# A wider tile of small columns, which moves the tiles of x and g in SBUF

### Which function is being tuned?

```python
# q, k, v: 2 batches, 8 heads, 768 positions, head size 64; n_sink = 4, window = 128
scores = np.matmul(q, k.transpose(0, 1, 3, 2)) / np.sqrt(64)
keep = (pos_k < n_sink) | ((rel >= 0) & (rel < window))      # rel = pos_q - pos_k
a = softmax(where(keep, scores, -1e9))
x = np.matmul(a, v)            # rearranged to 1536 tokens x 512
# layer 0, w_in 512 x 2048, w_out 2048 x 512
h = x @ w_in
g = where(h >= 1, h, where(h <= -1, 0, (h + 1) ** 2 / 4))
x = g @ w_out
# layer 1, weights of its own, same sizes
h = x @ w_in
g = where(h > 0, h, exp(min(h, 0)) - 1)
y = g @ w_out
```

### Which lines change?

The tile `small` gets 32 float32 columns (128 bytes) in each partition in place of 17 (68 bytes). Columns 0 to 16 are used as before, the others by nothing. The tiles declared behind it move, so that each tile of x and g begins at a multiple of 256 bytes. No instruction is added or taken away.

```diff
--- before.py
+++ after.py
@@ -105,7 +105,7 @@
         xy = sb("xy", [P, KT, TOK])
         ident = sb("ident", [P, P])
 
-        small = sb("small", [P, IN_FLIGHT * 4 * QB + 1])
+        small = sb("small", [P, 2 * IN_FLIGHT * 4 * QB])
         tops, totals = (small[:, n:n + IN_FLIGHT * 2 * QB].rearrange("p (s h j) -> p s h j", s=IN_FLIGHT, h=2)
                         for n in (0, IN_FLIGHT * 2 * QB))
         top, total = tops[:, 0, :, :], totals[:, 0, :, :]
```

### Where does the old version spend its time?

The page is one execution under the profiler, slowest core; times in us unless marked ns, Lnnn a source line. Parts: engine busy times, 40 slices in busy tenths (PEclk is TensorE's granted clock), DMA queues, the critical chain, the costliest instruction groups (busy, mean ns, idle before and its releaser), DMA issues.

```text
span 655.4 us, 12200 instructions
## 1 busy us (share of the span) xinstructions
PE 635.3 (97%) x4164; PEld 562.6 (86%) x4164; DVE 378.3 (58%) x994; ACT 350.0 (53%) x830; POOL 74.3 (11%) x147
## 2 busy tenths in 40 slices
PE   5789999999999999999999999999999999999997
PEld 3688889999999999999999988888888888888886
DVE  6799968886886788588757863322332222322221
ACT  5687756665665666566656563333443333533333
POOL 4111221320322122123000000000000000000000
PEclk9799999999999999999999999999999999999999
DMA  7674212320322222122044600000100000100001
GB/s 277 188 221 143 69 39 85 91 77 24 100 65 63 62 66 86 38 77 86 25 161 161 188 7 0 1 0 1 49 16 0 0 0 0 64 0 0 0 0 64
DMA packets 15275, 42.48 MB, mean 65 GB/s; under 512 B 2852, under 2 KB 4536, under 8 KB 15248
## 3 DMA queue, kind: packets, MB, share of 16 engines
q0 software_dynamic: 7040, 20.57, 10.7%
q1 hardware_dynamic: 8208, 21.56, 9.8%
HBM read 38.98 MB, written 3.15 MB: 64 GB/s over the span
## 4 chain that ended last, share of the span: by engine, by line
PE 88%; DVE 9%; ACT 1%; issue 1%; DMA 0%; ACTq 0%; SPq 0%; DVEq 0%
PE h_ps L507 13%; PE h_ps L509 13%; PE h_ps L508 13%; PE y_ps L522 10%; PE y_ps L524 9%; PE y_ps L523 9%; PE s_ps L524 3%; PE s_ps L523 3%; PE s_ps L522 3%; PE o_ps L490 3%; PE t_ps L470 2%; DVE wout_lo L840 1%; PE s_ps L461 1%; PE s_ps L460 1%; DVE win_lo L840 1%
## 5 line engine op out<-in xcount | busy, mean ns | idle before, releaser
L507 PE MATMUL h_ps<-x_hi,win_hi 128*128 128x256 f32 (+1 forms) x576 | 186.9, 324 | 0.4
L509 PE MATMUL h_ps<-x_hi,win_lo 128*128 128x256 f32 (+1 forms) x576 | 185.2, 321 | 0.0
L508 PE MATMUL h_ps<-x_lo,win_hi 128*128 128x256 f32 (+1 forms) x576 | 184.2, 320 | 0.0
L522 PE MATMUL y_ps<-g_hi,wout_hi 128*128 128x256 f32 (+1 forms) x480 | 147.1, 306 | 1.7 <-DVE g_lo L853 1.6
L524 PE MATMUL y_ps<-g_hi,wout_lo 128*128 128x256 f32 (+1 forms) x480 | 146.4, 305 | 0.0
L523 PE MATMUL y_ps<-g_lo,wout_hi 128*128 128x256 f32 (+1 forms) x480 | 145.9, 304 | 0.0
L870 DVE SCALAR_TENSOR_TENSOR g_full<-g_full,h_ps 128x512 f32<-128x512 f32 x48 | 33.1, 690 | 156.6 <-ACT g_full L675 156.6
L507 PEld LDWEIGHTS h_ps<-x_hi,win_hi 128*128 128x128 f32 x576 | 108.7, 189 | 10.6 <-DVE g_full L866 1.0
L508 PEld LDWEIGHTS h_ps<-x_lo,win_hi 128*128 128x128 f32 x576 | 109.2, 190 | 9.4
L509 PEld LDWEIGHTS h_ps<-x_hi,win_lo 128*128 128x128 f32 x576 | 108.9, 189 | 8.3
L662 ACT CAST g_hi<-g_full 128x256 fp32r<-128x256 f32 (+1 forms) x144 | 68.5, 476 | 68.6 <-DVE g_full L870 34.2
(11 more groups left out here) (109 smaller groups left out, 819.2 us busy)
## 6 DMA issues: line engine op xcount, KB each, us to landing
ks<-in_k POOLq DMA_DIRECT2D x40, 260.0 KB, 3.0
raw<-in_w_in SPq DMA_DIRECT2D x11, 512.0 KB, 4.3
raw<-in_w_out SPq DMA_DIRECT2D x11, 512.0 KB, 3.5
qs<-in_q POOLq DMA_DIRECT2D x40, 128.0 KB, 2.8
vals<-in_v POOLq DMA_DIRECT2D x20, 192.0 KB, 3.1
out_y<-xy SPq DMA_DIRECT2D x12, 256.0 KB, 2.1
xy<-in_w_in SPq DMA_DIRECT2D x5, 512.0 KB, 4.9
xy<-in_w_out SPq DMA_DIRECT2D x5, 512.0 KB, 4.0
```

Source lines behind the costliest of these rows:

```text
L507: pe.matmul(o, win_hi[:, k, f], x_hi[:, k, :], start=(k == 0), stop=False)
L508: pe.matmul(o, win_hi[:, k, f], x_lo[:, k, :], start=False, stop=False)
L509: last = pe.matmul(o, win_lo[:, k, f], x_hi[:, k, :], start=False, stop=(k == KT - 1))
L522: pe.matmul(o, wout_hi[:, t, cols], g_hi[:, t % GR, :], start=begin, stop=False, skip_group_check=True)
```

### How fast was the old version?

| | |
|---|---|
| median of 3 runs | 654.17 us (654.07 to 654.3) |
| the profiled execution: its own time | 657.06 us |
| the profiled execution: span | 655.4 us |
| mean granted TensorE clock | 0.995 |
| TensorE matmuls busy | 635.3 us (97%), 4164 instructions |
| TensorE weight loads busy | 562.6 us (86%) |
| VectorE busy | 378.3 us (58%) |
| ScalarE busy | 350.0 us (53%) |

### What happened to the run time?

The kernel needs nearly the same time, 0.31% less.

| | before | after |
|---|---|---|
| median of 20 runs each | 654.28 us | 653.41 us |
| lowest and highest | 653.96 to 657.55 | 650.88 to 654.90 |
| ratio after/before, of the means | | 0.9969, 95% interval 0.9955 to 0.9983 |
| the profiled execution: its own time | 657.06 us | 650.88 us |
| its span, its mean granted clock | 655.4 us, 0.995 | 649.1 us, 1.000 |

The change makes the kernel 0.3% faster by the ratio of the means; the two medians are only 0.13% apart. The two profiled executions are 6.2 us apart, though, and that must be taken apart before anything is read from them. The next two fences are stretches of TensorE, before and then after: busy us, matmuls started (x), granted clock, DMA share, GB/s.

A forecast was written before the change was run, and what follows sets the result against it. The prediction took TensorE's stream of matmuls to bound the kernel. It summed 654.2 us and a change of 0 to 654 us, range 622 to 656.

The forecast's parts named there:

- likeliest case: Whole kernel: the same instructions at the same matmul spacing, 654.2 + 0 = 654 us; within 0.2% had chance 0.46.
- TensorE sets the end: Where the change acts, the chain of waits is 88% TensorE, so a faster or slower matmul stream shows in full.
- elementwise work does not matter: Second layer: VectorE is busy for only 22.6 of 80 us, so faster elementwise work would hardly be seen.
- The same instructions at the same spacing: All h and y matmuls: moving their tiles leaves the spacing unchanged, adding 0 to 654.2 us.
- Nothing in the rows ties it to addresses: Lines reading x_hi, x_lo and g all step alike, so the profile gives no link between matmul overhead and addresses.
- a cost of reading the moving tile from an awkward start: Possible part of the matmul overhead, 19 ns at 512 columns and 12 at 256; faster had chance 0.41.
- The share of the overhead that is a cost of places: Matmuls of both layers: if 7 ns per 256 columns goes away, 16 us in each, giving 622 us; half gives 638.
- the part that grows with the columns: Matmul overhead at 512 columns less that at 256: 19 - 12 = 7 ns per 256 columns.
- about 635 us: Whole kernel: the time if the column-growing overhead goes away, the strongest way to the other side; faster had 0.41.
- Slower is possible only: TensorE's reads at the new places would have to collide with other engines' reads: some 2 us, 656 us; chance 0.13.

### Why was the prediction right in its number and wrong in its likeliest case?

The main cause of the measured outcome: TensorE bounds the kernel, and the spacing of its matmuls (the time from one start to the next) depends on the difference between the start of the moving tile and the start of the weights, mod 256 bytes. The change took that difference from 96 to 128 bytes. With it the spacing fell from 233.3 to 232.4 ns in layer 1. That the difference counts is shown by a kernel in which x and g stay at multiples of 256 bytes, as after the change, and the weights come to 0 mod 256 from 128, so that the difference is 0: it takes 645.8 us, the changed kernel 651.5 and the kernel before 654.2, all at full granted clock. TensorE alone, in trains of 48 matmuls with no other engine at work, shows the same dependence: 227.1 ns per 512-column matmul at a difference of 0, with both tiles at 128 mod 256 and with both at 0 alike, and 233.1 to 233.8 at 96. For the step that the change itself made the evidence is weaker: at 128 one train of five ran at 232.5 ns and four at 233.3 to 233.5, hardly better than at 96. The changed kernel has the lesser of the two, and what decides between them is open. With 256 columns, as in layer 0, the same step took TensorE alone from 119.6 to 119.8 ns to 118.8 in two trains, but 120.2 in a third.

- **That TensorE sets the end and that its spacing is seen in full: right.** With x and g 160 bytes further on than before, layer 1 went from 233.3 to 226.7 ns per matmul (544 cycles for 560 at 2.4 GHz); in 240 us of layer 1 1,061 matmuls started where 1,030 had. Layer 1 got 7.7 us shorter (268.57 to 260.92), and the whole kernel went from 654.2 to 645.8 us.
- **That no instruction is removed and elementwise work does not matter: right.** VectorE's busy time in 80 us of layer 1 is 22.60 us before and 22.76 after.
- **"The same instructions at the same spacing", the likeliest case: wrong.** The spacing fell by 0.9 ns with 512 columns (1.1 us over layer 1: 268.57 to 267.48 us) and the five later chunks of layer 0 got shorter by 1.9 us (288.00 to 286.09), about 1 ns for each of their 1,920 h and y matmuls if all of it is put down to them (the attention's tiles moved too). The forecast of 654 us still lies near the measured 653.41 us (ratio to before 0.9969) by luck and not by its mechanism: because the effect was small and because 11 of the 20 runs after had a dip of the granted clock near 20 to 30 us, which costs 2 to 3 us. At full clock the kernel before takes 654.2 us and the changed one 651.5.
- **"Nothing in the rows ties it to addresses": the reading that failed.** The prediction did name a cost of reading the moving tile from an awkward start as possible, and gave a faster kernel 0.41. It then noted that all matmul lines step alike and took this for a sign against an effect of places. But all weight tiles began at the same remainder and all tiles of x and g at another, so one common difference was to be expected to give one common spacing. Equal rows were no evidence on either side.
- **The share of the overhead that is a cost of places: mis-sized.** It was put at the part that grows with the columns, 7 ns per 256 columns, gone in both layers at once for 622 us. The best spacings measured with TensorE alone are 227.1 ns for 512 columns and 114.0 ns for 256, against 233.5 and 119.6 at the places before the change: some 6 ns in either width. (The 232.6 ns that it read for 512 columns, 344 matmuls in 80 us, were 0.7 short of the 233.3 between starts, and its "about 635 us" lies beside its own sums of 622 and 638; neither changes the account.) So what places can give back does not grow with the columns, and the part that does, 14 ns over the 213 of 512 columns against 7 over the 107 of 256, is still there at the best places. And the best places differ, 0 and 192 bytes of difference: where layer 1 is best, layer 0 is at 120 ns. The best whole kernel measured is 644.8 us, with a difference of 192. For the change itself the term was 0.9 ns per matmul in layer 1 and about 1 ns in layer 0, where the sum of the likeliest case had 0.
- **"Slower is possible only" by a collision with other engines, some 2 us: wrong in its condition.** A slower spacing exists, 234.3 ns in layer 1 with x and g at 32 mod 256 (a difference of 160), and TensorE alone has it too, at 234.0 to 234.2 ns. No other engine is needed. The 2 us came from no row, and that kernel was no slower as a whole, 652.9 us at full clock, since its layer 0 gained.

The Trainium skill, in "TensorE: Matmul & The Clock Gate", section "Back-to-back issue gap", says that in a stream of weight loads and matmuls the spacing is set by both operations. This agrees with the trace as far as moving the weights alone from 128 to 0 mod 256, with x and g at 0, took the spacing of layer 1 from 232.4 to 226.7 ns. The same section gives 518 cycles, 216 ns, for the isolated gap at 512 columns and some 131 ns sustained; the measurement decides against both as a figure for this kernel, where the shortest steady spacing is 226.7 ns.

What stays open is why the difference counts. It would fit if the read of the next weights meets the read of the current moving tile and their order repeats every 256 bytes, but no run here looked into that. Also open is what chooses between two spacings at one difference. With x of layer 1 alone moved by 32 bytes, so that its h product had a difference of 128 and its y product kept 96, layer 1 gained nothing (268.68 us for 268.57): inside its blocks h was at 233.2 ns on average and y at 233.9, where the kernel before has 233.0 and the changed one 232.4 in both. So the gain of one product was not to be had by itself there.

### What carries over to other kernels?

When TensorE is busy throughout, read the distance between starts of matmuls, not their durations, and compare it with the columns over 2.4 GHz: here 233 ns stood for 213. If it is longer, try the place of the moving tiles relative to the weights by a free gap of 32 to 224 bytes; it costs only those bytes, and the place that looks roundest need not be the best: here, with the weights at 128 mod 256, x and g at 64 or 128 took 644.8 and 645.8 us, at 0 651.5. Each width of the moving operand may want its own place, so try it by layer. The best layer 0 measured here and the best layer 1 together would give about 637 us, an estimate from the lengths of the two (644.8 us less 268.56 - 260.92 = 7.6); no run combined them. Read the gain from stretches at equal granted clock.

### What did the runs show of the hardware that had not been expected?

- The spacing of matmuls in float32r depends on the difference of the two operands' starts mod 256 bytes: with 512 columns 226.7 to 227.1 ns at 0, 229 at 64, 232.4 to 233.8 at 32, 96, 128, 192 and 224, and 234.0 to 234.3 at 160.
- With 256 columns the order is another one: some 120 ns at 0 and 96, 117.3 to 118.5 at 32, 64, 160 and 224, 118.8 or 120.2 at 128, and 114.0 or 117.9 at 192. The 114.0 was seen with the weights at 128 mod 256 and not with them at 0.
- One difference can have two spacings even with the weights at the same place: at a difference of 128 TensorE alone ran trains of 256 columns at 120.2 and at 118.8 ns, and of 512 columns at 232.5 and at 233.5, with the moving tile 256 bytes further on in the second of each pair.
- Some executions have a piece at 1.2 GHz near 20 to 30 us (0.66 mean granted clock there before, 1.00 after) and others none, which moves the time by 2 to 3 us in the same kernel.
